# GpSimd's order in a gated linear attention loop, with loads, gate portions and warm products moved

**Trace summary.** How to read it: one execution, slowest core, us unless ns; L and a number is a source line. 1 busy time by engine, 2 the same in 40 slices (tenths; PEclk the granted TensorE clock), 3 DMA queues, 4 the chain that set the end, 5 groups by cost and what they waited for, 6 DMA issues and landing times.

```text
span 469.8 us, 9523 instructions
## 1 busy us (share of the span) xinstructions
PE 448.3 (95%) x2980; PEld 409.2 (87%) x2980; DVE 339.2 (72%) x726; ACT 233.2 (50%) x494; POOL 212.2 (45%) x222
## 2 busy tenths in 40 slices
PE   7999999889999999999999997899999999999993
PEld 3788798789999999999999983589989999999893
DVE  5699899799997677767775757876576665765662
ACT  1697777498886667666666647212332223400000
POOL 3477777321121112111111100897499985986101
PEclk9999999999999999999999995999999999999997
DMA  4966776311201000100010087444854346412000
GB/s 130 298 185 161 193 185 177 91 45 44 70 3 43 0 1 1 42 0 0 0 42 0 0 273 262 112 134 138 233 144 135 113 135 218 140 62 80 20 10 2
DMA packets 36211, 46.08 MB, mean 98 GB/s; under 512 B 15596, under 2 KB 29040, under 8 KB 36176
## 3 DMA queue, kind: packets, MB, share of 16 engines
q1 hardware_dynamic: 33396, 38.02, 27.6%
q0 software_dynamic: 1824, 5.09, 3.9%
q10 hardware_dynamic: 956, 2.51, 1.5%
HBM read 41.57 MB, written 5.08 MB: 99 GB/s over the span
## 4 chain that ended last, share of the span: by engine, by line
PE 87%; DVE 5%; issue 2%; ACT 1%; POOL 1%; ACTq 0%; DVEq 0%; POOLq 0%
PE ps L1305 19%; PE ps L1307 19%; PE ps L1306 18%; PE ps L1242 4%; PE ps L1174 4%; PE ps L1483 3%; PE ps L1209 2%; PE ps L1321 2%; PE ps L1319 2%; PE ps L1348 2%; PE ps L1221 2%; PE ps L1250 2%; PE ps L1457 2%; PE ps L1455 2%; PE ps L1232 1%
## 5 line engine op out<-in xcount | busy, mean ns | idle before, releaser
L550 POOL TENSOR_SCALAR u_buf<-u_buf 128x384 f32<-128x384 f32 x64 | 33.8, 528 | 149.7 <-ACT u_buf L675 149.7
L570 POOL TENSOR_TENSOR wts<-raw,wts 128x1024 fp32r<-128x1024 f32 (+2 forms) x39 | 84.4, 2207 | 7.6 <-ACT wts L751 7.6
L751 ACT ACTIVATE wts<-raw 128x1024 fp32r<-128x1024 f32 (+2 forms) x42 | 40.1, 982 | 82.1 <-DMA raw<-w 82.1
L915 DVE SCALAR_TENSOR_TENSOR n_buf<-u_buf 128x384 f32<-128x384 f32 x64 | 35.5, 555 | 37.6 <-POOL u_buf L550 37.6
L1305 PE MATMUL ps<-wts,g_hi 128*128 128x320 f32 x192 | 59.5, 310 | 2.3 <-DVE g_lo L932 2.3
L1307 PE MATMUL ps<-wts,g_lo 128*128 128x320 f32 x192 | 59.3, 309 | 0.0
L1306 PE MATMUL ps<-wts,g_hi 128*128 128x320 f32 x192 | 59.0, 307 | 0.0
L675 ACT ACTIVATE u_buf<-ps 128x384 f32<-128x384 f32 x64 | 31.3, 489 | 45.8 <-PE ps L1321 45.7
L1305 PE MATMUL ps<-wts,hT 128*128 x152 | 48.5, 319 | 0.0
L1307 PE MATMUL ps<-wts,hT 128*128 x152 | 47.0, 309 | 0.0
L1306 PE MATMUL ps<-wts,hT 128*128 x152 | 46.9, 309 | 0.0
(11 more groups left out here) (227 smaller groups left out, 1165.0 us busy)
## 6 DMA issues: line engine op xcount, KB each, us to landing
raw<-w SPq DMA_DIRECT2D x14, 512.0 KB, 5.3
raw<-w SPq DMA_DIRECT2D x14, 480.0 KB, 6.0
raw<-w SPq DMA_DIRECT2D x14, 256.0 KB, 6.7
stage<-w_out SPq DMA_DIRECT2D x5, 480.0 KB
raw<-w SPq DMA_DIRECT2D x7, 320.0 KB, 7.7
stage<-w_in SPq DMA_DIRECT2D x4, 512.0 KB
kT_sb<-kT SPq DMA_DIRECT2D x24, 80.0 KB
sig_o<-o_gate ACTq DMA_DIRECT2D x3, 640.0 KB, 5.0
```

The source lines that it names most:

```text
L550: pool.tensor_scalar(u_buf[b][:], u_buf[b][:], E20, 0.0, ALU.min, ALU.max).then_inc(c_done, 1)
L570: pool.tensor_tensor(lo, src, hi.bitcast(F32), ALU.subtract).then_inc(raw_lo, 1)
L751: act.activation(hi, src, ACT.Copy).then_inc(raw_hi, 1)
L915: dve.scalar_tensor_tensor(out=n_buf[b][:], in0=u_buf[b][:], scalar=2.0, in1=u_buf[b][:], op0=ALU.add, op1=ALU.mult).then_inc(n_done, 1)
```

**Old kernel.**

- time, median of 3 runs: 471.86 us
- the profiled execution: 471.57 us, span 469.8 us
- TensorE busy: 448.3 us (95%)
- VectorE busy: 339.2 us (72%)
- ScalarE busy: 233.2 us (50%)
- GpSimd busy: 212.2 us (45%)
- 12 to 24 us: DMA engines: 0.99 busy, 297 GB/s
- 60 to 72 us: TensorE, VectorE: 12.00 and 11.47 us busy
- 72 to 84 us: TensorE, VectorE: 12.00 and 11.48 us busy
- 84 to 96 us: TensorE, VectorE: 10.26 and 8.73 us busy
- 96 to 108 us: TensorE, VectorE: 10.31 and 11.83 us busy
- 108 to 120 us: TensorE, VectorE: 12.00 and 11.86 us busy

**Task.**

```python
for t in range(S):                       # attention with a decaying state, 2 x 8 heads, 768 steps
    m_new = np.maximum(f_gate[:, :, t] + m, i_gate[:, :, t])
    f_stab, i_stab = np.exp(f_gate[:, :, t] + m - m_new), np.exp(i_gate[:, :, t] - m_new)
    C = f_stab * C + i_stab * outer(v_t, k_t);  n = f_stab * n + i_stab * k_t
    y[:, :, t] = sigmoid(o_gate_t) * (C @ q_t) / np.maximum(np.abs(n @ q_t), 1.0)
h = x @ w_in                             # feed-forward 320 -> 2048 -> 320
x = (h * np.tanh(softplus(h))) @ w_out
e = argmax(x @ w_gate)                   # one of 8 experts for each token, 320 -> 1024 -> 320
out = gate_w * sigmoid(x @ w_output_gate)[e] * (np.maximum(x @ w1[e], 0) @ w2[e])
```

**Modification.** GpSimd masks and weighs the next tile first and then splits a weight piece, after it has waited for this tile's decay of the state (in tiles that carry one). SyncE no longer waits for the stabilizer rows (`mrow_in`) before the second tile's loads, and loads tile t ahead of piece t - 1. ScalarE issues the output gate's second and third portions in iterations 1 and 4, and not at the start behind `mrow_in`; it makes the exponentials of tile 1 ahead of the first gate. TensorE has 8 warm products less at the start, 4 more after the last logits, and 16 for 18 before the expert rows. In the first feed-forward group the chunks of the first expert come one slot later, with two at the end, and the low part in slot 2 comes first. Among the raw expert pieces GpSimd splits one more and VectorE one less, behind 7 row loads for 8.

```diff
@@ -56,7 +56,7 @@
 E20 = float(np.exp(np.float32(20.0)))
 PAD_TOKEN = 4096.0
 CONSTS = 16
-RAW_DVE = 3
+RAW_DVE = 2
 XS_SEMS = 4
 NR = TILES * HEADS
 LOW = 32
@@ -73,8 +73,8 @@
 
 WARM = 1
 MORE_WARM = 2
-START_WARM = (4, 1, 2, 4, 8, 3)
-WARM_RANKS, WARM_ROWS, WARM_FIRST = 8, 18, 3
+START_WARM = (4, 1, 2, 4, 3)
+WARM_LOGITS, WARM_RANKS, WARM_ROWS, WARM_FIRST = 4, 8, 16, 3
 
 def build_program(nc, qT, kT, k_tok, v_tok, i_gate, f_gate, o_gate, w_in, w_out, w_gates, w1, w2, out):
     base = (nc.sbuf_base + 31) // 32 * 32
@@ -401,15 +401,16 @@
                 sp.wait_ge(mhl_ready, j + 1)
                 sp.dma_start(mrow[LOW * j:LOW * j + TILES, :].bitcast(F32).rearrange("t (h i) -> t h i", h=HEADS),
                              mhl[:, j, :].bitcast(F32)).then_inc(mrow_in, 16)
-            sp.wait_ge(mrow_in, 32)
             load_tile(1)
             mish_piece(0)
             mish_piece(1)
             sp.dma_start(wg[:, 0:2, :], w_gates[0:256].rearrange("(c p) n -> p c n", p=P)).then_inc(wg_in, 16)
             sp.dma_start(wg[0:64, 2, :], w_gates[256:DM]).then_inc(wg_in, 16)
-            for t in range(2, TILES):
+            load_tile(2)
+            for t in range(3, TILES):
                 load_tile(t)
-                mish_piece(t)
+                mish_piece(t - 1)
+            mish_piece(TILES - 1)
             def first_expert_loads():
                 for j in range(PIECES_PER_EXPERT):
                     n = piece_number(j)
...
@@ -535,12 +533,13 @@
             mask_exps(1)
             weigh_k(1)
             for t in range(1, TILES):
-                pool.wait_ge(xtile_done, t)
-                mish_split(t - 1)
                 if t < TILES - 1:
                     mask_exps(t + 1)
                     if (t + 1) % CHUNKS != CHUNKS - 1:
                         weigh_k(t + 1)
+                if t % CHUNKS != CHUNKS - 1:
+                    pool.wait_ge(decayed, updates(t))
+                mish_split(t - 1)
             mish_split(TILES - 1)
 
             def clamp(q, m):
@@ -569,13 +568,13 @@
                 pool.wait_ge(raw_hi, (e - 1) * PIECES_PER_EXPERT + j + 1)
                 pool.tensor_tensor(lo, src, hi.bitcast(F32), ALU.subtract).then_inc(raw_lo, 1)
 
-            for b in range(8):
+            for b in range(7):
                 load_rows(b)
             for j in range(RAW_DVE, PIECES_PER_EXPERT):
                 split_raw(1, j)
             for j in range(PIECES_PER_EXPERT):
                 split_raw(2, j)
-            for b in range(8, BLOCKS):
+            for b in range(7, BLOCKS):
                 load_rows(b)
             for e in range(SLOTS, EXPERTS):
                 for j in range(PIECES_PER_EXPERT):
@@ -611,9 +610,6 @@
             act.wait_ge(m_ready, 1)
             act.wait_ge(col_copied, 1)
             act.activation(r96[:], m96[:], ACT.Exp, bias=m_col[:], scale=-1.0).then_inc(r_exp, 1)
-            act.wait_ge(mrow_in, 32)
-            for c in range(1, 3):
-                load_ogate(c)
 
             def exps_of(t):
 
@@ -649,8 +645,8 @@
                 act.activation(wts[:, a:a + w], stage[t % 2][:, 0:w], ACT.Copy).then_inc(piece_hi, 1)
 
             exps_of(0)
+            exps_of(1)
             open_gate(0)
-            exps_of(1)
             piece_lead(0)
             open_gate(1)
             for t in range(1, TILES):
@@ -658,6 +654,9 @@
                     exps_of(t + 1)
                 turn_hi(t - 1)
                 piece_lead(t)
+                if t in (1, 4):
+                    act.wait_ge(exp_done, 2 * t + 4)
+                    load_ogate((t + 2) // 3)
                 if t + 1 < TILES:
                     open_gate(t + 1)
 
@@ -713,11 +712,12 @@
                 slot(0, m, first=True)
                 if m == 0:
                     turn_hi(TILES - 1)
-                    continue
-                if m == 1:
+                if m == 2:
                     act.wait_ge(xT_lo, 2 * TILES)
-                first_hi(m - 1)
-            first_hi(FCH - 1)
+                if m >= 2:
+                    first_hi(m - 2)
+            for m in range(FCH - 2, FCH):
+                first_hi(m)
             with act.Fori(1, GROUPS) as n:
                 for m in range(FCH):
                     slot(n, m)
@@ -907,6 +907,14 @@
 
                 s = n * FCH + m
                 b, b1 = m % 2, (m + 1) % 2
+                def part_lo():
+                    dve.wait_ge(hi_done, s - 1)
+                    if not (first and m < 4):
+                        dve.wait_ge(y_made, s - 3)
+                    dve.tensor_tensor(g_lo[b][:], g_buf[b][:], g_hi[b][:].bitcast(F32), ALU.subtract).then_inc(lo_done, 1)
+
+                if first and m == 2:
+                    part_lo()
                 if not last:
                     dve.wait_ge(c_done, s + 1)
                     if not (first and m < 2):
@@ -925,11 +933,8 @@
                         dve.wait_ge(hi_done, s - 2)
                         dve.wait_ge(lo_done, s - 2)
                     dve.tensor_tensor(g_buf[b1][:], q_buf[b1][:], w_buf[b1][:], ALU.mult).then_inc(g_done, 1)
-                if not (first and m < 2):
-                    dve.wait_ge(hi_done, s - 1)
-                    if not (first and m < 4):
-                        dve.wait_ge(y_made, s - 3)
-                    dve.tensor_tensor(g_lo[b][:], g_buf[b][:], g_hi[b][:].bitcast(F32), ALU.subtract).then_inc(lo_done, 1)
+                if not (first and m < 3):
+                    part_lo()
 
             def keep_acc(n):
                 dve.wait_ge(y_made, n * FCH + FCH)
@@ -957,11 +962,12 @@
                 slot(0, m, first=True)
                 if m == 0:
                     turn_lo(TILES - 1)
-                    continue
-                if m == 1:
+                if m == 2:
                     dve.wait_ge(piece_lo, MISH_PIECES)
-                first_lo(m - 1)
-            first_lo(FCH - 1)
+                if m >= 2:
+                    first_lo(m - 2)
+            for m in range(FCH - 2, FCH):
+                first_lo(m)
             with dve.Fori(1, GROUPS) as n:
                 for m in range(FCH):
                     slot(n, m)
@@ -1279,11 +1285,10 @@
             pe.wait_ge(consts, 8)
             pe.wait_ge(r_tok_ready, 1)
             pe.matmul(ps[0:PR, INTER_PS, 0:TILES * HEADS], last_row[:], r_tok[:], start=True, stop=True).then_inc(a_made, 1)
-            keep_warm(INTRA_PS, START_WARM[4])
             pe.wait_ge(mrow_in, 32)
             weights(1)
             pe.wait_ge(gT_ready, 1)
-            keep_warm(KV_PS, START_WARM[5])
+            keep_warm(KV_PS, START_WARM[4])
             pe.wait_ge(ones_built, 2)
             pe.wait_ge(a_ready, 2)
             for t in range(TILES - 1):
@@ -1406,6 +1411,7 @@
                 else:
                     pe.wait_ge(x2T_done, GTILES * (GROUPS - 1) + 1 + i // 2)
                 last_logits(i)
+            keep_warm(EY_PS, WARM_LOGITS)
 
 
             pe.wait_ge(mask_done, 1)
```

More of the change, by code:

```diff
@@ L491, in split_piece @@
                 nonlocal n_split
[L492 to L495, removed]
+                pool.wait_ge(piece_hi, n_split + 1)
+                pool.tensor_tensor(lo, src, hi.bitcast(F32), ALU.subtract).then_inc(piece_lo, 1)
                 n_split += 1
@@ L500, in mish_split @@
                 if n < 2 * NKC:
-                    c, half = n // 2, n % 2
-                    at_ = c * FF + half * 1024
+                    at_ = n // 2 * FF + n % 2 * 1024
                     split_piece(wts[:, W_IN_HI + at_:W_IN_HI + at_ + 1024],
```

**Forecast.** TensorE and VectorE were taken as full in the tile loop, about 6.2 us a tile, leaving gains at the edges: 1.5 + 0.7 + 1.3 = 3.5 us, with nothing for routing, giving 468.4 us, range 464.5 to 472.0.

**Outcome.** The edit cost 5.7% of the run time.

The changed kernel is slower by 5.7%, by a ratio to the kernel before of 1.0572 with a 95% interval from 1.0541 to 1.0602; the median of its 4 runs is 508.44 us (498.39 to 517.86). The forecast was 468.4 us, with a range from 464.5 to 472.0.

What follows compares the result with a forecast made beforehand.

Steps and rivals of the forecast that it cites:

- the term for the group boundaries: Tiles 5 and 11: with the split behind the decay, VectorE some 0.6 us earlier, shortening TensorE's waits; 0.7 us in all.
- the clock of the tile loop: Tile loop: TensorE and VectorE full, steady period about 6.2 us a tile; clock mentioned only for the routing, counted as nothing.
- The strongest way to slower: Tile loop: ScalarE stalls on trailing weight pieces, 0.3 us a tile for ten tiles, near 474 us; chance of slower 0.14.
- The start: Before tile 0: ScalarE's first exponentials no longer wait 4.3 us for the stabilizer rows' DMA; 1.5 us of it counted.
- The first feed-forward group: First low part goes ahead of the next slot, cutting TensorE's 1.7 us wait; 1.3 us counted, as VectorE may give some back.

**Why the prediction was wrong.**

**The main cause.** GpSimd's new order costs the whole 5.7%, by way of TensorE's clock. With that order put back in the changed kernel, and all else left changed, the time was 470.57 us (ratio 0.9999); with that order alone put into the kernel before, it was 522.00 us (ratio 1.1068). In all 28 executions of kernels with the new order, in all tiles or all but one or two, the time was 484.08 us or more; with the old order it was so in 5 of 41, and where the split was replaced by a fill with zeros in 3 of 4. The step from the order to the clock is read in the traces. The masks and keys of the next tile come first, so the weight split (2.35 us) starts when they end, and in several tiles that is when VectorE begins its row of small operations between SBUF operands. The first of them that starts beside the split is held until the split ends: 2.33 us in place of 0.16 in the changed kernel. VectorE is then late with the next tile's probabilities, TensorE waits 1.3 to 2.8 us for them, and its granted clock falls to 0.50, during the wait's last part or up to 2.4 us behind it, in each of the seven profiles with such a wait. In two of them a shorter wait of 0.87 and 0.93 us came first, with no fall behind it. Where the split meets the small operations differs between executions: with the same program up to there, one wait was 0.93 us in one profile and 2.56 us in another.

**What the clock costs.** A tile takes 6.1 us from decay to decay in the kernel before (67.40, 73.52 and 79.65 us) and 11.7 us in the changed kernel at the lower clock (80.52, 92.24, 103.95 us). In the profiled execution the clock was low for 105.8 us and 46.0 us were lost (517.85 less 471.86), 0.43 of the low stretch. In seven further kernels with a fall, the loss against the kernel before on the same chip was 0.43 to 0.48 of the low stretch, from 12 us lost in 27 us to 52 us lost in 109 us. What a profiled execution lost is told by how long its clock was low, whatever made it fall.

**The step that failed: the term for the group boundaries.** The prediction put the split behind the decay, counted VectorE some 0.6 us earlier there, and took 0.7 us for TensorE's shorter waits at tiles 5 and 11. The decay did fall from 1.14 us and more to 0.49. But I followed the split only to where it was taken away, and not the 2.35 us to where it was put. With tile 1's split alone moved back ahead of the masks, and the clock still up, TensorE's wait of 0.59 us in tile 5 went, but the one in tile 6 grew from 0.31 to 1.61 us. With seven warm products in tile 6 as well, the clock was up in tile 11, and there TensorE waited 2.50 us and not 0.69: the splits held an operation on two SBUF operands for 2.51 us in place of 0.48.

```profile
91.41 2.51 DVE L879 TENSOR_TENSOR xtile<-y_sb,sig_o 128x320 f32<-128x320 f32 x1
...
95.47 1.34 PE L1252 MATMUL ps<-v_sb,prob 128*128 128x41 f32 x8 [2.50 <-issue]
```

The rows before already hinted at it: the decay (at 79.65 us, two SBUF operands) didn't end before the split had (78.21 to 80.44 us), while the products out of the banks beside it took their usual 1.28 us a pair (timeline of the kernel before):

```profile
78.05 1.28 DVE L823 TENSOR_TENSOR prob<-ps,exp_sb 128x512 f32<-128x512 f32 x2
...
78.21 2.23 POOL L495 TENSOR_TENSOR wts<-stage,wts 128x960 fp32r<-128x960 f32 x1 [1.45 <-DVE xtile L884]
```

VectorE's next SBUF-only operations were the small ones, on the way to the probabilities that TensorE waits for. The page "SBUF — State Buffer" of the Trainium skill, section "Who interferes with whom", says that a VectorE instruction with two SBUF inputs contends with a GpSimd instruction that reads SBUF, and not with one that only writes it. The traces agree: the two-input operation on 128x8 numbers took 2.34 us beside the subtraction and 0.17 us beside a fill with zeros. That sentence doesn't cover the operation that was held 2.33 us in the changed kernel, which has one SBUF input; beside the fill that one took at most 0.41 us.

**The step that was missing: the clock of the tile loop.** The prediction took TensorE, busy 12.00 of 12 us, as the fixed pace of the loop, and spoke of the clock only for the routing. In the changed kernel TensorE is busy 20.00 of 20 us in the low stretch as well. The busy share doesn't tell how near the kernel stands to a fall, and it stood near one: of 31 executions of the kernel before, five took 500.98 to 521.43 us, at a mean granted clock of 0.881 to 0.923 in the four for which it is on record (the others with a record: 0.984 to 0.993). The times and clocks are like those of the changed kernel (498.39 to 517.86 us, 0.883 to 0.927), but no trace of one was kept, so where their clock fell isn't shown. With the new order such executions became the rule. What the trace before did show was that TensorE's waits in the loop were short, 0.69 us at most up to 85 us; that was what the order put at risk. Longer waits of 1.06 and 1.69 us followed at the start of the feed-forward, among products 320 to 384 columns wide, with no fall. The page "TensorE: Matmul & The Clock Gate" of the Trainium skill, section "HAM oscillation — how this bites in real kernels", tells of a matmul loop whose clock falls behind waits of about 3 to 5 us for its data. The traces agree in kind and not in size: each of the eight kernels' first falls came with or behind a wait of 1.15 to 2.8 us for VectorE.

**The strongest way to slower was another one.** I had named ScalarE's waits for the weight pieces, at 0.3 us a tile for ten tiles and 474 us in all; by the prediction's own sum that is 3 us more than 468.4, or 471.4. In the changed kernel those waits came to 1.5 us between 12 and 62 us, and they don't explain the result: with the old order put back they came to 5.3 us, 2.5 the longest, and there was no fall in 10 executions. They may not be nothing, though: with the split replaced by a fill with zeros, which takes the collision away, three of four executions still lost 23 to 30 us, and in the profiled one a wait of 3.30 us for a piece came ahead of the fall. One took 470.42 us, with no fall. Whether that wait caused it isn't shown, and what share the late pieces have in the changed kernel itself stays open.

**The terms that held, and came to nothing.** The start: the state's first product began at 13.98 us, 2.4 us earlier, where I counted 1.5, and 2.1 us of that were left at the first feed-forward product (85.21 for 87.33 us). The first feed-forward group, read where the clock stayed up, in the changed kernel with GpSimd's old order (timeline):

```profile
85.21 0.42 PE L1309 MATMUL ps<-xT,wts 128*128 128x384 f32 x1
...
93.08 0.53 ACT L687 ACTIVATE g_hi<-g_buf 128x384 fp32r<-128x384 f32 x1
...
93.63 0.56 DVE L913 TENSOR_TENSOR g_lo<-g_buf,g_hi 128x384 fp32r<-128x384 f32 x1 [0.59 <-ACT g_hi L687]
...
94.25 0.19 PEld L1309 LDWEIGHTS ps<-wts,g_hi 128*128 128x128 f32 x1 [0.27 <-DVE g_lo L913]
```

The first low part follows its high part by 0.02 us, and the product that waited for it starts at 94.25 us and not at 98.12: 3.9 us gained up to there, 1.8 of them in the group, where I counted 1.3. Part of it was given back at once, in a group in which VectorE had been busy for 11.8 of 12 us before: TensorE now waits 1.24 us for the next low part, whose product starts at 98.49 us for 100.93. At the last product of the input projection in the four groups 1.7 us were left (268.9 for 270.6 us), and the profiled spans are 468.6 and 469.8 us. So with the old order the change is worth nothing that 10 runs could measure (0.9974 to 1.0025), where I had counted 2.8 us for these two terms.

**What stays open.** That the collision's wait is what brings the clock down is argued from their order in the traces. With one wait filled by warm products the profiled fall came at 55 us and not at 30; but that kernel lost some 30 us in all four executions, and the changed kernel no more than 27 us in two of its four, so the filling isn't shown to have moved anything. No run kept the collision and filled all waits. In seven of the eight kernels with a fall the clock stays down for the rest of the attention, with TensorE busy all the time, and comes back among the feed-forward's wider products; none of these runs explains it.

**What to carry to other kernels.**

When a long GpSimd operation is moved, look at which VectorE operations will run beside it at the new place, and whether their operands lie in SBUF; a 0.16 us operation can cost as much as the whole of the one beside it. Where TensorE runs a chain of small products at the full clock, count every new wait that a change may open there (1.15 to 2.8 us here) as a risk for the clock, and read the granted clock by windows before anything else. When a fix at one place only moves the fall to another tile, look for the cause in what all tiles share, and first compare several executions of one kernel: here kernels that were the same program up to tile 4 differed in whether the clock fell there, so a single profile couldn't show what a fix had moved.

**What the runs showed of the hardware that was not expected.**

TensorE's granted clock can stay at its lower level for 106 us while the engine is busy 20.00 of every 20 us; with seven warm products added to one tile it came back after 20.5 us, while these products ran, where in the profile without them it had stayed low for 61.4 us. A kernel whose trace shows the full clock through its loop can run at a lower mean clock in other executions: the kernel before took 500.98 to 521.43 us in 5 of 31. An instruction on 128x8 numbers can take 2.34 us on VectorE beside a GpSimd subtraction, and 0.17 us beside a GpSimd fill of the same region.
